# Attention with r also loaded by head, and the bonus term as a masked diagonal of the scores

## What was changed

r is loaded a second time in a form in which each head has its own columns, with zeros in the other head's rows (two more blocks of rk, 256 KB each); v is loaded in one form instead of two. With it, one instruction scales r for both heads, and the last level (b = 1) reads the loaded r directly. The bonus term becomes a product of k*u (ku, made by ScalarE in bonus_k) with r, one per batch and half block, into a bank of its own (ps_d); VectorE copies its diagonal into a_half under a mask, ahead of level 3. The ruk operations, the product with ones, the product with v and the add are gone, and ScalarE copies y out of PSUM (copy_y) ahead of its merges.

```diff
 HC = C // 2
 POOL_LEVELS = 4
 ACT_LEVELS = 3
-LATE = NL - POOL_LEVELS
+LATE = NL - POOL_LEVELS - 1
 K_LEVELS = NL - 2
-LATE_OPS = [2 * b for b in LEVELS[POOL_LEVELS:]]
+LATE_OPS = LEVELS[POOL_LEVELS:NL - 1]
+MASKS = (NL - ACT_LEVELS) * HC // 2
...
-        ruk = sb("ruk", [128, TB])
-        ruk_hi = sb("ruk_hi", [128, TB], F32R)
-        ruk_lo = sb("ruk_lo", [128, TB], F32R)
-        av = sb("av", [128, TB])
+        ku = sb("ku", [128, B, C])
         y_sb = [sb(f"y_sb{i}", [128, TB]) for i in range(2)]
+        k_late = sb("k_late", [128, B, C])
+        r_late = [sb(f"r_late{i}", [128, B, 2, C // 2]) for i in range(LATE)]
         at[0] = angles
         h_raw = [sb(f"h_raw{i}", [128, TB]) for i in range(HB)]
         h_ang = [sb(f"h_ang{i}", [128, TB]) for i in range(HB)]
...
+        def by_head(q):
+            return rk[q % 2][:, BLOCKS, :].rearrange("p z f -> p (z f)").rearrange("p (a h c) -> p a h c", a=B, h=2)
...
-            def load_v(c, q, free=False):
+            def load_v(c, q, free=False, last=False):
                 c, q = c + q // Q, q % Q
                 if not free:
-                    sp.wait_ge(y_added, 4 * c + q + 1)
+                    sp.wait_ge(pv_done if last else st_done, 4 * c + q + 1)
                     sp.sem_inc(passed_sp, 1)
-                sp.dma_start(vv[q % 2][:, :, :], v_groups[4 * c + q, :, :, :]).then_inc(v_in[q % 2], 16)
+                sp.dma_start(vv[q % 2][:, :], v_groups[4 * c + q, :, :]).then_inc(v_in[q % 2], 16)
...
                     pool.wait_ge(level_done, used(c, q, lev, POOL_LEVELS))
-                    for i, par in enumerate((lev % 2, 1 - lev % 2)):
-                        rows = slice(par * HP, par * HP + D)
-                        src = g[rows, R_T, :].rearrange("p (a n t i) -> p a n t i", a=B, t=2, i=b)[:, :, :, 1, :]
-                        dst = r_sc[n % RING][rows, :, par, :].rearrange("p a (n i) -> p a n i", i=b)
-                        if i == 1:
-                            pool.wait_ge(r_scaled, 1 + 2 * POOL_LEVELS * (4 * c + q) + 2 * lev + 1)
-                        pw = pw_up[rows, q, 0:b].unsqueeze(1).unsqueeze(1).broadcast_to([D, B, C // (2 * b), b])
-                        nc.gpsimd.tensor_tensor(dst, src, pw, ALU.mult).then_inc(r_scaled, 1)
+                    src = by_head(q).rearrange("p a h (n t i) -> p (a h n) t i", t=2, i=b)[:, :, 1, :]
+                    dst = r_sc[n % RING][:, :, :, :].rearrange("p a h (n i) -> p (a h n) i", i=b)
+                    pw = pw_up[:, q, 0:b].unsqueeze(1).broadcast_to([128, TB // b, b])
+                    nc.gpsimd.tensor_tensor(dst, src, pw, ALU.mult).then_inc(r_scaled, 1)
...
-                act.wait_ge(level_done, START + NL * (4 * c + q) - LATE + i + 1)
-                for par in range(2):
-                    rows = slice(par * HP, par * HP + D)
-                    b = LEVELS[POOL_LEVELS + i]
-                    src = rk[q % 2][rows, R_T, :].rearrange("p (a n t i) -> p a n t i", a=B, t=2, i=b)[:, :, :, 1, :]
-                    dst = r_late[i][rows, :, par, :].rearrange("p a (n i) -> p a n i", i=b)
-                    for p in range(b):
-                        nc.scalar.activation(dst[:, :, :, p], src[:, :, :, p], ACT.Copy,
-                                             scale=pw_up[rows, q, p:p + 1] if p else 1.0).then_inc(r_late_done, 1)
+                act.wait_ge(level_done, START + NL * (4 * c + q - 1) + POOL_LEVELS + i + 1)
+                b = LEVELS[POOL_LEVELS + i]
+                src = by_head(q).rearrange("p a h (n t i) -> p (a h n) t i", t=2, i=b)[:, :, 1, :]
+                dst = r_late[i][:, :, :, :].rearrange("p a h (n i) -> p (a h n) i", i=b)
+                for p in range(b):
+                    nc.scalar.activation(dst[:, :, p], src[:, :, p], ACT.Copy,
+                                         scale=pw_up[:, q, p:p + 1] if p else 1.0).then_inc(r_late_done, 1)
+            def bonus_k(c, q):
+                c, q = c + q // Q, q % Q
+                act.wait_ge(rk_in[q % 2], 16 * (2 * c + q // 2 + 1))
+                act.wait_ge(diag_done, 4 * c + q)
+                nc.scalar.activation(ku[:, :, :].rearrange("p a c -> p (a c)"), rk[q % 2][:, K_T, :], ACT.Copy,
+                                     scale=wu_sb[:, 1, q:q + 1]).then_inc(ku_done, 1)
+            def copy_y(c, q):
+                act.wait_ge(pv_done, 2 + 4 * c + q + 1)
+                act.wait_ge(y_moved[q % 2], 16 * (1 + MOVES * c + (len(feature_pieces(q - 2)) if q >= 2 else 0)))
+                nc.scalar.activation(y_sb[q % 2][0:PR, :], ps_y[q % 2][0:PR, :], ACT.Copy).then_inc(y_added, 1)
             def front(c, q, more=True, between=None):
                 a, half = a_sb[q % 2], a_half[q % 2]
                 act.wait_ge(pv_done, 4 * c + q + 1)
+                if q >= 2 or not (isinstance(c, int) and c == 0):
+                    copy_y(c if q >= 2 else c - 1, q - 2 if q >= 2 else q + 2)
                 for lev in range(ACT_LEVELS):
                     b, n = LEVELS[lev], NL * q + lev
                     if lev == 1 and between:
                         between()
-                act.wait_ge(ruk_done, 4 * c + q + 1)
...
+                    bonus_k(c, q + 1)
                     late_r(c, q + 1, LATE - 1)
             def split_x(c, tile):
...
-            def u_term(c, q):
-                dve.wait_ge(v_in[q % 2], 16 * (2 * c + q // 2 + 1))
-                dve.wait_ge(u_done, 4 * c + q + 1)
-                dve.wait_ge(y_added, 2 + 4 * c + q)
-                nc.vector.tensor_tensor(av[0:PR, :], ps_u[0:PR, :], vv[q % 2][0:PR, V_T, :],
-                                        ALU.mult).then_inc(av_done, 1)
             def front(c, q, more=True, split=None):
                 c, q = c + q // Q, q % Q
                 g, half = rk[q % 2], a_half[q % 2]
-                nc.vector.scalar_tensor_tensor(ruk[0:PR, :], g[0:PR, R_T, :], wu_sb[0:PR, 1, q:q + 1],
-                                               g[0:PR, K_T, :], ALU.mult, ALU.mult).then_inc(ruk_done, 1)
                 dve.wait_ge(pv_done, 4 * c + q + 1)
                 nc.vector.tensor_tensor(r_st[q % 2][:, :, :],
                                         g[:, R_T, :].rearrange("p (a c) -> p a c", a=B),
...
                 dve.wait_ge(merged_act, sum(ACT_COPIES) * (4 * c + q + 1))
+                dve.wait_ge(diag_done, 4 * c + q + 1)
+                dve.sem_inc(passed_dve, 1)
+                nc.vector.copy_predicated(
+                    half[:, :, :], mask_sb[:, MASKS:].unsqueeze(1).broadcast_to([128, 2 * B, HC]),
+                    ps_d.rearrange("p (h i) -> p h i", i=HC)).then_inc(merged_diag, 1)
                 for lev in range(ACT_LEVELS, NL):
-                    if lev == NL - 1:
-                        dve.wait_ge(ruk_hi_done, 4 * c + q + 1)
-                        nc.vector.tensor_tensor(ruk_lo[0:PR, :], ruk[0:PR, :], ruk_hi[0:PR, :].bitcast(F32),
-                                                ALU.subtract).then_inc(ruk_lo_done, 1)
                     if more and lev > ACT_LEVELS:
                         scale_k(c, q + 1, [lev - ACT_LEVELS - 1])
                     b, n = LEVELS[lev], NL * q + lev
...
                     if lev > ACT_LEVELS:
                         dve.wait_ge(merged_dve, RING + 4 * (4 * c + q) + lev - ACT_LEVELS)
+                    else:
+                        dve.wait_ge(merged_diag, 4 * c + q + 1)
                     dve.wait_ge(level_done, START + NL * Q * c + n + 1)
                     dve.sem_inc(passed_dve, 1)
...
-            def finish(c, q, last):
-                if not last:
-                    dve.wait_ge(st_done, 2 + 4 * c + q + 1)
-                    for par in range(2):
-                        rows, cols = slice(par * HP, par * HP + D), slice(par * HP, par * HP + D)
-                        s = state[rows, q, :, cols]
-                        nc.vector.scalar_tensor_tensor(
-                            s, s, w_sq[rows, 7, q:q + 1], ps_s[rows, :].rearrange("p (a e) -> p a e", a=B)[:, :, cols],
-                            ALU.mult, ALU.add).then_inc(state_new, 1)
-                dve.wait_ge(pv_done, 2 + 4 * c + q + 1)
-                dve.wait_ge(av_done, 1 + 4 * c + q + 1)
-                dve.wait_ge(y_moved[q % 2], 16 * (1 + MOVES * c + (len(feature_pieces(q - 2)) if q >= 2 else 0)))
-                nc.vector.tensor_tensor(y_sb[q % 2][0:PR, :], ps_y[q % 2][0:PR, :], av[0:PR, :],
-                                        ALU.add).then_inc(y_added, 1)
+            def new_state(c, q):
+                dve.wait_ge(st_done, 2 + 4 * c + q + 1)
+                for par in range(2):
+                    rows, cols = slice(par * HP, par * HP + D), slice(par * HP, par * HP + D)
+                    s = state[rows, q, :, cols]
+                    nc.vector.scalar_tensor_tensor(
+                        s, s, w_sq[rows, 7, q:q + 1], ps_s[rows, :].rearrange("p (a e) -> p a e", a=B)[:, :, cols],
+                        ALU.mult, ALU.add).then_inc(state_new, 1)
```

(106 more changed lines are left out.)

15 lines of the change are left out of this document (removed).

## The program it belongs to

```python
# r, k, v: (4 batches, 8 heads, 768 steps, 48 channels); w, u: (8, 48)
for t in range(S):
    cur = np.einsum('bhd,bhe->bhde', u[None] * kt, vt)
    y[:, :, t] = np.einsum('bhd,bhde->bhe', rt, state + cur)
    state = w[None, :, :, None] * state + np.einsum('bhd,bhe->bhde', kt, vt)
```

## Baseline

| what | value |
|---|---|
| median of the runs | 1487.74 us |
| the profiled execution: its time, its span | 1487.54 us, 1485.4 us |
| busy over the span: TensorE, VectorE, ScalarE, GpSimd | 1425.4, 906.6, 688.0, 478.4 us |
| 20 to 260 us (attention), busy of 240: TensorE, VectorE, ScalarE, GpSimd | 194.0, 216.2, 215.7, 217.1 us |
| granted clock of TensorE, 50 to 80 us; 80 to 110; 170 to 200; 230 to 260 | 0.80; 0.97; 0.74; 0.99 |
| levels' r on GpSimd, one instruction (48x256), 192 of them | 1.007 us mean |
| levels' k on VectorE, one instruction (112x256), 120 of them | 0.747 us mean |
| GpSimd's subtraction w_split (128x512), 72 of them | 1.418 us mean |
| granted clock, mean over 20 to 260 us | 0.90 |
| rk: one load of 768 KB, issue to landing | 4.4 us |

### Profiler output for the unedited kernel

The page is one execution under the profiler, slowest core; times in us unless marked ns, Lnnn a source line. Parts: engine busy times, 40 slices in busy tenths (PEclk is TensorE's granted clock), DMA queues, the critical chain, the costliest instruction groups (busy, mean ns, idle before and its releaser), DMA issues.

```text
span 1485.4 us, 24790 instructions
## 1 busy us (share of the span) xinstructions
PE 1425.4 (96%) x8646; PEld 1135.0 (76%) x8646; DVE 906.6 (61%) x1135; ACT 688.0 (46%) x1376; POOL 478.4 (32%) x424
## 2 busy tenths in 40 slices
PE   7887887999999999999999999999999999999998
PEld 4665665788888888888888888888877888888886
DVE  8989888533433343333433343335489989899887
ACT  8888899411111111111211111112377777777775
POOL 8988999411010110110100101101154434344332
PEclk9888889899999999999999999999999999999999
DMA  4443444211011011110110111101100000000011
GB/s 152 137 140 125 135 146 141 90 36 36 15 43 35 15 35 42 36 35 14 36 42 14 35 35 31 46 14 36 36 0 21 21 0 22 21 21 0 1 64 64
DMA packets 24263, 73.12 MB, mean 49 GB/s; under 512 B 4128, under 2 KB 4256, under 8 KB 24224
## 3 DMA queue, kind: packets, MB, share of 16 engines
q1 hardware_dynamic: 24080, 72.64, 14.9%
q10 hardware_dynamic: 144, 0.00, 0.0%
HBM read 63.15 MB, written 4.77 MB: 46 GB/s over the span
## 4 chain that ended last, share of the span: by engine, by line
PE 84%; ACT 8%; issue 4%; DVE 4%; POOL 0%; DVEq 0%; ACTq 0%; POOLq 0%
PE ps L1042 40%; PE ps L1052 39%; ACT r_late L503 4%; ACT a_half L527 2%; PE ps L1015 1%; PE ps L1019 1%; PE ps L987 1%; DVE a_half L757 1%; DVE k_sc L710 1%; ACT a_sb L521 1%; ACT x_hi L549 1%; ACT a_sb L541 0%; PE ps L974 0%; PE ps L1000 0%; DVE state L771 0%
## 5 line engine op out<-in xcount | busy, mean ns | idle before, releaser
L1042 PE MATMUL ps<-x_hi,w_split 128*128 (+1 forms) x1728 | 588.1, 394 | 0.0
L1052 PE MATMUL ps<-h_hi,w_split 128*128 128x512 f32 x1728 | 581.7, 390 | 3.2 <-POOL h_lo L458 3.2
L796 DVE SCALAR_TENSOR_TENSOR h_lo<-ps,h_hi 128x512 fp32r<-128x512 f32 x192 | 132.8, 692 | 490.5 <-ACT h_hi L602 490.3
L602 ACT ACTIVATE h_hi<-ps 128x512 fp32r<-128x512 f32 x192 | 114.8, 598 | 644.2 <-PE ps L1042 644.1
L1052 PEld LDWEIGHTS ps<-h_hi,w_split 128*128 128x128 f32 x1728 | 324.4, 188 | 81.7 <-POOL h_lo L458 6.7
L1042 PEld LDWEIGHTS ps<-x_hi,w_split 128*128 128x128 f32 x1728 | 323.4, 187 | 77.9 <-issue 0.2
L1042 PE MATMUL ps<-x_lo,w_split 128*128 (+1 forms) x864 | 340.5, 394 | 0.0
L1052 PE MATMUL ps<-h_lo,w_split 128*128 128x512 f32 x864 | 339.5, 393 | 0.0
L422 POOL TENSOR_TENSOR w_split<-w_raw,w_split 128x512 f32 (+1 forms) x72 | 102.0, 1418 | 700.8 <-ACT w_split L554 700.8
L458 POOL TENSOR_TENSOR h_lo<-h_ang,h_hi 128x512 fp32r<-128x512 f32 x96 | 126.3, 1316 | 263.7 <-ACT h_hi L624 263.7
L396 POOL TENSOR_TENSOR r_sc<-rk,pw_up 48x256 f32<-48x256 f32 x192 | 190.7, 1007 | 17.8 <-PE ps L974 3.9
(11 more groups left out here) (83 smaller groups left out, 1185.0 us busy)
## 6 DMA issues: line engine op xcount, KB each, us to landing
rk<-rk_groups SPq DMA_DIRECT2D x24, 768.0 KB, 4.4
vv<-v_groups SPq DMA_DIRECT2D x24, 512.0 KB, 3.4
p_bc<-p_rows SPq DMA_DIRECT2D x48, 256.0 KB, 3.2
w_raw<-w_up SPq DMA_DIRECT2D x12, 768.0 KB, 4.8
w_raw<-w_dn SPq DMA_DIRECT2D x12, 768.0 KB, 5.4
out<-acc SPq DMA_DIRECT2D x5, 768.0 KB, 3.7
x_raw<-y_sb SPq DMA_DIRECT2D x36, 96.0 KB, 2.4
x_raw<-y_sb SPq DMA_DIRECT2D x12, 64.0 KB, 2.0
```

The source lines that it names most:

```text
L602: nc.scalar.activation(h_hi[k % HB][:, :], ps[:, k % 2, :], ACT.Relu).then_inc(relu_hi, 1)
L796: nc.vector.scalar_tensor_tensor(h_lo[k % HB][:, :], ps[:, k % 2, :], 0.0, h_hi[k % HB][:, :].bitcast(F32), ALU.max, ALU.subtract).then_in ...
L1042: last = nc.tensor.matmul(ps[:, k % 2, :], up(parity, w, i, k % FT), x[:, i, ds(col, TB)], start=i == 0 and n == 0, stop=i == KT - 1 and n ...
L1052: last = nc.tensor.matmul(ps_acc[half][:, m, :], down(parity, w, ft, m), h[k % HB][:, :], start=ft == 0 and n == 0, stop=ft == FT - 1 and ...
```

## On the chip

Slower: a run takes 1.8% more time than it did.

The changed kernel takes 1513.97 us (median of four runs, 1510.28 to 1517.2) against 1486.59 us for the kernel before, run beside it: a ratio of 1.0182, 95% interval 1.0155 to 1.021. It is 27 us slower.

What follows compares the result with a forecast made beforehand. The prediction took the once-per-group loop through ScalarE and VectorE as the bound. Full-clock groups +23 us, low-clock groups -5, start -2 and VectorE -7 made net +9 us: 1497 us, range 1474 to 1514.

Steps and rivals of the forecast that it cites:

- +11 for the groups: Attention groups: full-clock loss of 23 us, less 5 us at the low clock and 7 us won back by VectorE.
- -2 for the start: Start of the kernel: a shorter start was to give back 2 us.
- nothing for the end: Hand-over from attention to the experts: the prediction had no term for it.
- The hidden savings: Each group's wait for VectorE: ScalarE's dropped ruk_hi and r_late work was hidden there; GpSimd sheds perhaps 2.4 us a group.
- The loop's growth of 1.3 us: Group loop: ku and copy_y, 0.63 us each on ScalarE after a_sb, lengthen it from 9.79 to 11.1 us.
- VectorE's gain of a third of a microsecond: VectorE's scalings of k: less disturbed by a less busy GpSimd, they may win back this much a group.
- +23 for the full clock: About 18 of the 24 groups run at the full clock and pay the loop's growth: +23 us.
- -5 for the low clock: Groups at the low clock, bound by TensorE, lose two u products, about -1 us each: -5 us.
- -7 for VectorE: All groups: VectorE's scalings, less slowed by GpSimd, win back 7 us in all.
- The rivals: Other explanations tested: the wider rk load with GpSimd's wait for it, or VectorE's masked diagonal copy; no chances given.
- The prediction's way to the other side: VectorE's stretch shrinks 1.5 us, loop closes at 9.6, kernel near 1477 us; chance of over 0.3% faster 0.26.

## Afterwards

### Why the prediction had the direction right and the size wrong

**The main cause.** The change puts more of ScalarE's work between a_sb (its last step of a group) and its first merges of the next. This place lies on a loop that closes once per group: ScalarE merges, VectorE merges under masks, ScalarE makes a_sb, then whatever ScalarE does before it merges again. That last stretch grew from 0.94 us in an undisturbed group (1.33 as a mean) to 2.51. Two runs show that this is the cause. With ku and the second level of r_late moved to where ScalarE waits for VectorE, and nothing else altered, the changed kernel took 1485.98 us, level with before (ratio 0.9989, 0.9968 to 1.0011). And the kernel before, given two extra ScalarE copies at those places and nothing of the change, took 1509.93 us (ratio 1.016), most of the change's 1.0182. Two further moves gained little: with ku alone moved the changed kernel took 1509.14 us, and with the copy of y moved as well as the other three 1511.65, because the load of rk stands behind the moves of y on one queue and then came late. In the profiled spans the loop has 14.6 of the 23.1 us that the change costs; the start (3.7) and the end (4.8) have the rest. The moved instructions did not take those away: the kernel that was level with before still lost 1.7 us at the start and 3.3 at the end, and won 6.4 in its groups.

**The steps that failed.** The forecast was +9 us: +11 for the groups, -2 for the start, and nothing for the end. Measured are +14.6, +3.7 and +4.8. The start had the wrong sign, the end stood at nothing without a reason, and the loss and the gain inside the groups were both put too small. Each is taken up below.

**The hidden savings.** The prediction said that what ScalarE and GpSimd shed is hidden behind VectorE and brings nothing. For the most part it held: ScalarE's wait ahead of a_sb grew to 57.6 us in all over 20 waits (before 8.5 us over 8), and GpSimd's busy time fell by 59 us while the kernel got slower. But ScalarE's part was not all hidden. In 12 of the 22 groups of the kernel before, a_sb started 0.02 to 0.03 us behind ScalarE's own last r_late, and VectorE's last merge had ended 0.23 to 0.30 us ahead of a_sb. The group that the prediction read is one of them: VectorE ended at 164.90, and a_sb started at 165.16, right behind

```profile
164.62 0.51 ACT L503 ACTIVATE r_late<-rk,pw_up 48x128 f32<-48x128 f32 x1
```

In the kernel after, VectorE ended this stretch in every group.

**The loop's growth of 1.3 us.** The prediction added up ku and the copy of y at 0.63 us each and let the rest stand. The stretch behind a_sb grew by 1.57 us in an undisturbed group, not 1.3: ku and the copy of y came in about as priced (0.63 and 0.49 us from start to start), but the two r_late instructions behind ku were taken to cost what the last level's two did. Both pairs have 256 elements a partition; the new ones, on 128 partitions instead of 48 and with a wider stride, took 0.67 and 0.77 us instead of 0.44 each, 1.37 us to the start of the copy of y where the old pair took 0.92 to the merges. Whether the partitions or the stride cost this wasn't separated. The prediction's 11.1 us for a group stands against measured groups of 10.67 to 13.56.

**VectorE's gain of a third of a microsecond.** The prediction had GpSimd's lighter load give VectorE back 0.3 us a group. VectorE's stretch fell by 0.51 us as a mean (5.18 to 4.67), but 0.1 of it is ScalarE's: to the end of VectorE's last merge it was 5.03 us before and 4.63 after. The shortest stretches were 4.12 and 4.13 us, with GpSimd busy for 1.6 and 0.8 us of them. Scalings of k that were not disturbed took 0.42 to 0.47 us; beside GpSimd's scaling of r one of them took 1.15. The masked copies of the diagonal (0.75 us) and of the levels did not lengthen. By the Trainium skill, "SBUF — State Buffer", section "Who interferes with whom", a VectorE instruction with two inputs in SBUF contends with a GpSimd instruction that reads SBUF. This trace agrees: the scalings have two such inputs, the masked merges read scores from PSUM and only their mask from SBUF.

**The sum for the groups.** +23 for the full clock, -5 for the low clock and -7 for VectorE made +11 us. Measured are +14.6 us for 22 groups, nearer than its parts: the stretch behind a_sb added 26 us (1.18 a group, where +23 and -5 make 18), and VectorE's took 11 back, not 7. The two misses partly cancel, which is luck. Before, six groups had taken over 12 us, five of them at a granted clock of 0.59 to 0.68 and one at 1.00; after, four did (12.18 to 13.56). At the low clock ScalarE had waited for TensorE behind a_sb before the change (a stretch of 2.88 to 3.43 us in four groups), so there was room in them for the longer work, as the prediction had it.

**The start, the step that failed first.** The prediction gave back 2 us for a shorter start. The profile shows +3.7. The first merges do start 2.6 us earlier, but the first group then takes 16.10 us instead of 9.75, because one scaling of k stands for 4.86 us. GpSimd and VectorE in the kernel after, then TensorE, which waits for it:

```profile
8.41 6.09 DVE L710 TENSOR_TENSOR k_sc<-rk,pw_dn 112x256 f32<-112x256 f32 x5
...
8.60 5.62 POOL L381 TENSOR_TENSOR r_sc<-rk,pw_up 128x512 f32<-128x512 f32 x4 [6.04 <-DVE dp_sum L686]
...
16.65 4.96 POOL L381 TENSOR_TENSOR r_sc<-rk,pw_up 128x512 f32<-128x512 f32 x4
...
17.60 4.86 DVE L710 TENSOR_TENSOR k_sc<-rk,pw_dn 112x256 f32<-112x256 f32 x1
...
21.57 0.60 POOL L387 TENSOR_TENSOR k_late<-rk,pw_dn 112x256 f32<-112x256 f32 x1
...
22.52 0.66 PE L977 MATMUL ps<-r_sc,k_sc 128*64 128x128 f32 x8 [2.55 <-DVE k_sc L710]
```

The same stretch of the kernel before:

```profile
18.68 6.94 POOL L396 TENSOR_TENSOR r_sc<-rk,pw_up 48x256 f32<-48x256 f32 x8
...
19.13 0.57 DVE L710 TENSOR_TENSOR k_sc<-rk,pw_dn 112x256 f32<-112x256 f32 x1
...
19.95 0.61 DVE L710 TENSOR_TENSOR k_sc<-rk,pw_dn 112x256 f32<-112x256 f32 x1
```

GpSimd's four wide scalings and k_late run back to back, and VectorE's scaling ends only after the last of them, at 22.46; beside the eight narrow ones it took 0.6 us. Such a scaling stands at this place in the profiles of all six kernels that have the change (3.69 to 4.87 us; 4.45 with less of rk loaded), and in neither of the two without it (at most 0.96). That GpSimd's wide instructions make it is argued from this overlap, and no run tested it. They do not always: of the five scalings from 8.41 on, beside the same four wide instructions, one took 0.42 us and four 1.48 to 1.50 each. What sets the two places apart stays open. Of the 6.35 us by which the first group grew, this scaling has 4.3, and ScalarE's stretch behind a_sb 1.0 (0.95 to 1.99).

**The end, which the prediction left out.** The prediction had no term for the hand-over to the experts. From the last group's merges on the kernel is 4.8 us longer. ScalarE now copies y ahead of the first relu of the experts, and that copy waits for the attention's last products. In the kernel after TensorE then waits for the relu:

```profile
303.54 0.60 ACT L499 ACTIVATE y_sb<-ps 112x512 f32<-112x512 f32 x1 [5.78 <-PE ps L1012]
304.03 1.08 ACT L602 ACTIVATE h_hi<-ps 128x512 fp32r<-128x512 f32 x2
304.66 1.29 DVE L781 SCALAR_TENSOR_TENSOR h_lo<-ps,h_hi 128x512 fp32r<-128x512 f32 x2 [8.43 <-ACT h_hi L602]
305.40 0.50 PE L1035 MATMUL ps<-x_hi,w_split 128*128 128x512 f32 x1 [1.91 <-DVE h_lo L781]
```

Before, the first relu ran at 278.53, ahead of those products, and TensorE did not stop. That is 1.9 us. The same wait of 1.91 us stands in the profiles of all six kernels in which ScalarE copies y, and in neither of the two others. The granted clock was also low here, 0.52 from 290 to 295 us and 0.80 to 300, where the kernel before had 1.00 in the same part of its work. With less of rk loaded it was 1.00 there too, and the end was longer than before by 1.8 us alone. So the other 2.9 us go with the clock, as far as single profiles can show.

**The rivals.** Loading 768 KB of rk a group instead of 1280 moved the kernel to 1508.0 us and left its mean group at 11.66, so the larger load is at most a small part (6 us). Without the masked copy of the diagonal it took 1504.82 us, still 1.1% over before, so the copy has at most a third of the loss (9 of 27 us). The prediction's way to the other side, a VectorE stretch shorter by 1.5 us, did not come: the shortest one is 4.12 us against 4.78 before, 0.7 less.

**The size as a whole.** +9 us was forecast and +27 measured (+23 in the two profiled spans). Of the 14 us between +9 and +23, the start has 6, the end 5 and the groups 4; the other 4 us lie between the profiled executions and the medians. The profiled execution of the changed kernel was its quickest, at a granted clock of 0.985 over the whole span against 0.974 to 0.977 in the other three.

### What to carry to other kernels

When all engines look nearly full, find the loop that closes once per step and ask of every instruction that a change adds on which side of the wait in that loop it stands: the same three ScalarE instructions cost 28 us more behind a_sb than ahead of the wait for VectorE. Before moving a step later, follow what starts behind it on the in-order queues, since the copy of y held up the next load of rk and made a new loop of 12.2 us. Check also whether the stretch that you call another engine's is ended by that engine: in 12 of the 22 groups before, ScalarE's own hidden work ended it. Price the first step and the hand-over to the next stage by themselves: here they were nearly two fifths of the change in the span.

### What the runs showed of the hardware that was not expected

One VectorE instruction with two SBUF inputs (a scaling of k) stood for 4.86 us while four GpSimd instructions of 1.24 to 1.28 us and one of 0.60 ran back to back. In the same kernel, at 8.76 to 14.5 us, four such scalings beside four GpSimd instructions of the same kind took only 1.48 to 1.50 us each. In the groups behind the first the longest was 2.17 us (before the change, 2.62), and undisturbed ones took 0.42 to 0.47.

The granted clock over 20 to 260 us differed from kernel to kernel, in one profiled execution of each: 0.90 before, 0.94 after the change (group 11.65 us), 0.86 with ku alone moved (11.54), 0.90 with ku and r_late moved (10.70), 0.84 with the copies added to the kernel before (11.88). It follows neither the length of the group nor TensorE's busy time (194, 181, 191, 198 and 192 us of 240), and these runs give no rule for it. Executions of one and the same kernel differ as well: over the whole span the kernel before had from 0.994 (1479.56 us) down to 0.977 (1492.99 us). So a part of each gain and loss above can be the clock's, and the runs do not separate it.
